# Attention and two MoE layers on one core: the split of the first experts' weights is moved between engines and later in time

**Profile.** The page is one execution under the profiler, slowest core; times in us unless marked ns, Lnnn a source line. Parts: engine busy times, 40 slices in busy tenths (PEclk is TensorE's granted clock), DMA queues, the critical chain, the costliest instruction groups (busy, mean ns, idle before and its releaser), DMA issues.

```text
span 675.4 us, 13023 instructions
## 1 busy us (share of the span) xinstructions
PE 641.2 (95%) x4265; PEld 551.9 (82%) x4266; DVE 283.6 (42%) x574; ACT 196.7 (29%) x420; POOL 376.6 (56%) x257
## 2 busy tenths in 40 slices
PE   6888788899999999999999999999999999999997
PEld 5777677797888888888888888788998998998996
DVE  4666776682122333223323312345364176056040
ACT  1334433402122122222212222234523435144212
POOL 3776776056469999999999996988030020000000
PEclk9999999979999999999999999999999999999999
DMA  9988886217934444444444443342021011100102
GB/s 300 360 259 271 266 269 196 54 51 217 334 105 138 140 155 123 129 152 140 139 133 133 146 148 95 100 139 55 27 79 48 16 32 64 48 1 14 49 1 79
DMA packets 59829, 87.85 MB, mean 130 GB/s; under 512 B 5568, under 2 KB 33120, under 8 KB 59680
## 3 DMA queue, kind: packets, MB, share of 16 engines
q1 hardware_dynamic: 41504, 63.97, 30.0%
q0 software_dynamic: 3440, 11.27, 5.8%
q10 hardware_dynamic: 14848, 12.08, 5.6%
HBM read 71.30 MB, written 17.84 MB: 132 GB/s over the span
## 4 chain that ended last, share of the span: by engine, by line
PE 88%; DVE 5%; issue 3%; ACT 2%; DMA 1%; POOL 0%; DVEq 0%; ACTq 0%; SPq 0%; POOLq 0%
PE ps L878 33%; PE ps L868 22%; PE ps L748 4%; PE ps L799 4%; PE ps L915 3%; PE ps L875 3%; PE ps L879 3%; PE ps L784 2%; PE ps L866 2%; PE ps L869 2%; PE ps L778 2%; PE ps L723 2%; PE ps L896 1%; PE ps L764 1%; PE ps L1056 1%
## 5 line engine op out<-in xcount | busy, mean ns | idle before, releaser
L648 POOL TENSOR_TENSOR w_lo<-stage,w_hi 128x1024 f32 x48 | 115.3, 2402 | 8.0 <-POOL w_hi L646 8.0
L646 POOL TENSOR_TENSOR w_hi<-stage,zero 128x1024 f32 x48 | 92.4, 1926 | 5.8 <-issue 5.8
L868 PE MATMUL ps<-w_lo,w_hi 128*128 128x288 f32 (+1 forms) x252 | 86.0, 341 | 0.0
L424 POOL TENSOR_TENSOR q_blocks<-q_in,consts_sb 64x512 f32<-64x512 f32 (+2 forms) x61 | 57.4, 941 | 38.7 <-PE ps L784 31.8
L878 PE MATMUL ps<-w_lo,ht_hi 128*128 x184 | 72.8, 395 | 0.0
L878 PE MATMUL ps<-w_lo,xt_hi 128*128 x184 | 72.7, 395 | 0.0
L1472 DVE TENSOR_TENSOR xt_lo<-ps,xt_hi 128x512 fp32r<-128x512 f32 x25 | 17.3, 692 | 119.8 <-ACT xt_hi L1144 119.8
L868 PE MATMUL ps<-w_hi 128*128 128x288 f32 (+1 forms) x189 | 64.6, 342 | 0.0
L868 PE MATMUL ps<-w_hi,w_lo 128*128 128x288 f32 (+1 forms) x189 | 64.6, 342 | 0.0
L878 PE MATMUL ps<-w_hi,ht_hi 128*128 x161 | 63.7, 396 | 0.0
L878 PE MATMUL ps<-w_hi,ht_lo 128*128 x161 | 63.6, 395 | 0.0
(11 more groups left out here) (207 smaller groups left out, 1488.6 us busy)
## 6 DMA issues: line engine op xcount, KB each, us to landing
stage<-in_w SPq DMA_DIRECT2D x64, 512.0 KB, 3.6
y_slots<-y_sb ACTq DMA_DIRECT2D x24, 256.0 KB, 2.3
q_in<-in_q_t SPq DMA_DIRECT2D x16, 288.0 KB, 3.1
k_in<-in_k_t SPq DMA_DIRECT2D x16, 288.0 KB, 3.6
x_rows<-x_sb ACTq DMA_DIRECT2D x16, 288.0 KB, 5.3
kn_in<-in_k_n SPq DMA_DIRECT2D x16, 256.0 KB, 4.5
v_in<-in_v_n SPq DMA_DIRECT2D x16, 256.0 KB, 4.4
out<-out_sb SPq DMA_DIRECT2D x16, 256.0 KB, 2.0
```

The lines of the kernel that those rows point to most:

```text
L424: return eng.tensor_tensor(q_blocks[d, u, h, t].rearrange("p (c t) -> p c t", c=n), q_in[d, u, t].rearrange("p (c t) -> p c t", c=n), q_de ...
L646: nc.gpsimd.tensor_tensor(hi, stage[:, j % HP, :], zero[:, 0:1].broadcast_to([P, PIECE]), ALU.add).then_inc(hi_done, 1)
L648: nc.gpsimd.tensor_tensor(lo, stage[:, j % HP, :], hi.bitcast(F32), ALU.subtract).then_inc(split_done, 1)
L868: nc.tensor.matmul(to, *p, start=False, stop=False)
```

**Old kernel.**

| what | value |
|---|---|
| time, median of 3 runs | 676.73 us (676.04 to 677.69) |
| profiled execution: its time, its span | 677.39 us, 675.4 us |
| TensorE busy (share of the span) | 641.2 us (95%) |
| VectorE, ScalarE, GpSimd busy | 283.6 (42%), 196.7 (29%), 376.6 us (56%) |
| TensorE busy from 60 to 100 us (attention) | 32.03 of 40 us |
| TensorE busy from 220 to 260 us (experts) | 40.00 of 40 us |
| GpSimd busy from 220 to 260 us | 38.50 of 40 us |

**Computes.**

```python
def _attn_ref(q, k, v):                      # decayed linear attention, no softmax
    scores = scale * np.matmul(q, k.transpose(0, 1, 3, 2))
    Dmat = np.where(rel >= 0, gamma[:, None, None] ** rel[None], 0.0)
    return np.matmul(scores * Dmat[None], v)

def _moe_ref(x, w_gate, w_local, w1, w2):    # one expert for each token
    logits = np.einsum('bsd,de->bse', x, w_gate)
    local_gate = 1.0 / (1.0 + np.exp(-np.einsum('bsd,de->bse', x, w_local).squeeze(-1)))
    for b in range(B):
        for s in range(S):
            e = argmax(logits[b, s]) if s == 0 or local_gate[b, s] < 0.5 else prev_e
            out[b, s] = p[e] * (np.maximum(x[b, s] @ w1[e], 0.0) @ w2[e])

def _moe2_ref(x, w_in, w_spatial, b_spatial, w_out):
    h = np.maximum(x @ w_in, 0.0)            # halves u and v; v is normalised
    v_s = np.einsum('ts,bsd->btd', w_spatial, v_n) + b_spatial[None, :, None]
    return (u * v_s) @ w_out
```

**Modification.** During attention VectorE makes no low parts. ScalarE scales k there, in place of GpSimd, and makes the high parts of pieces 0 to 3 alone, a quarter of a piece to a pair; GpSimd makes their low parts, a quarter to a pair. Of the other twelve pieces of experts 0 and 1, 4 to 11 get their high part from ScalarE and their low part from GpSimd, and 12 to 15 both from GpSimd, behind attention and between the gathers. The state sum gets two PSUM banks (one before), the scores two (three before); TensorE issues the state product ahead of the scores of two steps on, and starts scores when two of the four scalings of q are done.

```diff
-        score_ps = ps[0:R, 0:3, 0:2 * R]
+        score_ps = ps[0:R, 0:2, 0:2 * R]
-        state_ps = ps[:, 6, 0:DH]
+        state_ps = [ps[:, bank, 0:DH] for bank in (2, 6)]
+        BY_ACT_WHOLE = NP_E // 2
+        BY_POOL = 2 * NP_E - NP_E // 2
...
 def _(sp):
-                if n:
-                    weights_in(n - 1)
-            weights_in(NPAIRS - 1)
+                if n % 4 == 0:
+                    weights_in(n // 4)
+            for piece in range(BY_ACT_WHOLE, 2 * BY_ACT_WHOLE):
+                weights_in(piece)
+            for t in range(SURE, TILES):
+                sp.dma_start(y_slots[t * P:(t + 1) * P, :], no_rows).then_inc(y_filled, 16)
+            for piece in range(2 * BY_ACT_WHOLE, BY_POOL):
+                weights_in(piece)
...
-            for t in range(SURE, TILES):
-                sp.dma_start(y_slots[t * P:(t + 1) * P, :], no_rows).then_inc(y_filled, 16)
+            for piece in range(BY_POOL, 2 * NP_E):
+                weights_in(piece)
...
 def _(pool):
+            def quarter_lo(q):
+                n, part = q // 4, q % 4
+                t = slice(part * (PIECE // 4), (part + 1) * (PIECE // 4))
+                hi, lo = weights_of(n)
+                pool.wait_ge(hi_done, q + 1)
+                nc.gpsimd.tensor_tensor(lo[:, t], stage[:, n % HP, t], hi[:, t].bitcast(F32),
+                                        ALU.subtract).then_inc(quarter_done, 1)
+                pool.wait_ge(quarter_done, q + 1)
+                if part == 3:
+                    pool.sem_inc(split_done, 1)
+            def whole_lo(n, hi_made):
+                hi, lo = weights_of(n)
+                pool.wait_ge(hi_done, hi_made)
+                nc.gpsimd.tensor_tensor(lo, stage[:, n % HP, :], hi.bitcast(F32), ALU.subtract).then_inc(split_done, 1)
...
                         for h in range(2):
                             scale_q(nc.gpsimd, u, hp, h, RN - 1, RN).then_inc(q_scaled, 1)
                         pool.wait_ge(q_scaled, 4 * n + 4)
-                        pool.wait_ge(kn_here[u], 16 * (4 * i + 2 * half + hp // 2 + 1))
-                        nc.gpsimd.tensor_tensor(
-                            k_dec[:, u, :, :], kn_in[:, u, :, :],
-                            k_decay_c[:, hp:hp + 1, :].broadcast_to([R, RN - 1, P]), ALU.mult).then_inc(k_scaled, 1)
-                        pool.wait_ge(k_scaled, n + 3)
+                        quarter_lo(n - 1)
+            quarter_lo(NPAIRS - 1)
+            for n in range(BY_ACT_WHOLE, 2 * BY_ACT_WHOLE):
+                whole_lo(n, HI_QUARTERS + 2 * (n - BY_ACT_WHOLE) + 2)
             pool.wait_ge(slots_split, 1)
...
+            for t in range(4):
+                gather_x(t)
+            for t in range(4):
+                gathered(t)
+            for n in range(2 * BY_ACT_WHOLE, BY_POOL):
+                whole_lo(n, HI_QUARTERS + 2 * (n - BY_ACT_WHOLE) + 2)
+            for t in range(4, 8):
+                gather_x(t)
+            for t in range(4, 8):
+                gathered(t)
+            for n in range(BY_POOL, 2 * NP_E):
+                pool.wait_ge(stage_in[n % HP], 16 * (n // HP + 1))
+                hi, _ = weights_of(n)
+                nc.gpsimd.tensor_tensor(hi, stage[:, n % HP, :], zero[:, 0:1].broadcast_to([P, PIECE]), ALU.add).then_inc(hi_done, 1)
+                whole_lo(n, hi_count(n))
             AHEAD = 3
-            for t in range(TILES + AHEAD):
+            for t in range(8, TILES + AHEAD):
...
 def _(pe):
-                    pe.wait_ge(q_scaled, 4 * n + 4)
+                    pe.wait_ge(q_scaled, 4 * n + 2)
...
-                pe.wait_ge(state_ready, (RN - 1) * n + c + 2)
+                pe.wait_ge(state_ready, (RN - 1) * n + c + 1)
...
+                if c < RN - 1:
+                    state_of(i, b2, hp, c)
                 if m + 2 < len(STEPS):
                     scores(*STEPS[m + 2])
-                if c < RN - 1:
-                    state_of(i, b2, hp, c)
                 output(i, b2, hp, c)
...
 def _(act):
+            def scale_k(n, h):
+                b, hp, u = n // HP, n % HP, n % 2
+                d = slice(h * DH, (h + 1) * DH)
+                act.wait_ge(kn_here[u], 16 * (n // 2 + 1))
+                ins = nc.scalar.mul(k_dec[:, u, :, d], kn_in[:, u, :, d], k_decay_c[:, 2 * hp + h:2 * hp + h + 1])
...
-                if n and c >= 3:
-                    weights_hi(n - 1, c - 3)
+                if n + 1 < NPAIRS and c in (1, 3):
+                    scale_k(n + 1, c // 2)
+                if c == RN - 1:
+                    weights_hi(n // 4, n % 4, 4)
             rows_of(NPAIRS - 1, 0)
             rows_of(NPAIRS - 1, 1)
-            for part in range(2):
-                weights_hi(NPAIRS - 1, part)
+            for n in range(BY_ACT_WHOLE, 2 * BY_ACT_WHOLE):
+                for part in range(2):
+                    weights_hi(n, part, 2)
             act.wait_ge(less_ready, 1)
             nc.scalar.activation(r_exp[:, :, :], r_exp[:, :, :], ACT.Exp).then_inc(act_step, 1)
+            for n in range(2 * BY_ACT_WHOLE, BY_POOL):
+                for part in range(2):
+                    weights_hi(n, part, 2)
...
 def _(dve):
-                if c == 0 and n > 1:
-                    weights_lo(n - 2, 1)
-                if c == 4 and n:
-                    weights_lo(n - 1, 0)
-            weights_lo(NPAIRS - 2, 1)
...
-            for part in range(2):
-                weights_lo(NPAIRS - 1, part)
```

More of the change, by code:

```diff
@@ L49, in decay_tables @@
     q_decay = (ofrow.T[:, :, None] ** (i + 1)[None, None, :]) * scale
-    k_decay = ofrow[None, :, :] ** (C - 1 - i)[:, None, None]
+    k_decay = gamma[None, :] ** (C - 1 - i)[:, None]
     s_decay = ofrow.T ** C
@@ L110, in build @@
     add_const("k_decay", kd_np)
-    K_END = rows_const.shape[1]
     add_const("s_decay", sd_np)
@@ L288, in build @@
     q_decay_c = cc("q_decay").rearrange("r (a i) -> r a i", a=HP)
-    k_decay_c = cc("k_decay", R).rearrange("j (a r) -> j a r", a=HP)
+    k_decay_c = cc("k_decay", R)
     s_decay_c = cc("s_decay")
@@ L296, in build @@
         ps = ctx.enter_context(nc.psum_tensor("ps", [P, 8, BANK], F32))
-        score_ps = ps[0:R, 0:3, 0:2 * R]
+        score_ps = ps[0:R, 0:2, 0:2 * R]
         out_ps = ps[:, 3:5, 0:R]
         turn_ps = [ps[0:C, bank, 0:(NC // 2) * (P + G)].rearrange("p (c w) -> p c w", c=NC // 2) for bank in (5, 7)]
-        state_ps = ps[:, 6, 0:DH]
+        state_ps = [ps[:, bank, 0:DH] for bank in (2, 6)]
         q_decay_in = sem("q_decay_in")
-        k_decay_in = sem("k_decay_in")
         inside_in = sem("inside_in")
@@ L317, in build @@
         first_q = sem("first_q")
-        first_k = sem("first_k")
         q_scaled = sem("q_scaled")
@@ L333, in build @@
         split_done = sem("split_done")
+        quarter_done = sem("quarter_done")
         held = sem("held")
@@ L416, in build, with hi_count @@
         EARLY = 2
+        BY_ACT_WHOLE = NP_E // 2
+        BY_POOL = 2 * NP_E - NP_E // 2
+        HI_QUARTERS = 4 * BY_ACT_WHOLE
+        HI_BY_ACT = HI_QUARTERS + 2 * (BY_POOL - BY_ACT_WHOLE)
+        def hi_count(n):
+            return HI_BY_ACT + n - BY_POOL + 1
         STEPS = [(i, b2, hp, c) for i in range(B // 2) for b2 in range(2) for hp in range(HP) for c in range(RN)]
@@ L508, in _ @@
                     sp.wait_ge(first_q, 4)
-                    sp.wait_ge(first_k, 1)
                 sp.dma_start(q_in[:, u, :], q_t[ds(n, 1)].rearrange("a p s -> (a p) s")).then_inc(q_here[u], 16)
@@ L581, in _, with weights_of @@
             pool.sem_inc(split_done, HP)
-            pool.sem_inc(k_scaled, 3)
+            def weights_of(n):
+                return (w[:, n // NP_E, n % NP_E * PIECE:(n % NP_E + 1) * PIECE] for w in (w_hi, w_lo))
+            def quarter_lo(q):
[12 more added lines that the diff above has]
+                nc.gpsimd.tensor_tensor(lo, stage[:, n % HP, :], hi.bitcast(F32), ALU.subtract).then_inc(split_done, 1)
             nc.gpsimd.memset(lists_tok[:, :, :], 0.0).then_inc(slots_now, 1)
@@ L593, in _ @@
                         if n == 1:
-                            pool.wait_ge(decays_rest_in, 32)
+                            pool.wait_ge(decays_rest_in, 16)
                         pool.wait_ge(q_here[u], 16 * (4 * i + 2 * half + hp // 2 + 1))
@@ L599, in _ @@
                             scale_q(nc.gpsimd, 0, 0, 0, 0, EARLY).then_inc(q_scaled, 4)
-                            pool.wait_ge(k_decay_in, 16)
                             continue
@@ L623, in _, with gather_x, gathered @@
                 pool.wait_ge(x_stored[u], 16 * (BP // 2) + 1)
+            def gather_x(t):
+                nc.gpsimd.indirect_dma_start(xg[:, t, :], None, x_rows, bass.IndirectOffsetOnAxis(ap=slot_token[:, t:t + 1], axis=0)).then_inc(x_gather[t % 4], 16)
+            def gathered(t):
+                pool.wait_ge(x_gather[t % 4], 16 * (t // 4 + 1))
+                pool.sem_inc(x_gathered, 1)
+            for t in range(4):
[13 more added lines that the diff above has]
```

(49 more changed lines are left out.)

**Estimate beforehand.** GpSimd feeding the experts was the bound: 23.5 + 2 - 15 = 10.5 us late, half absorbed by 5.49 us of waiting; about 5 us late against some 3.5 us spare loses 1.5 us, forecast 678 us (671 to 685).

**Outcome.** The edit cost 3.8% of the run time.

The kernel became slower: 703.0 us (median of four runs, 702.3 to 705.46) against 677.2 (676.73 before a fourth run of it was added), a ratio of 1.0385 (95% interval 1.0349 to 1.0421). The span of the profiled execution is 700.5 us against 675.4.

The account below looks back on a forecast made before the run.

Parts of the forecast that it names:

- the direction: Whole kernel: slower by over 0.2% 0.45, within 0.2% 0.23, faster by over 0.2% 0.32.
- where the lateness would be paid: Last layer: GpSimd, 10.5 us late through expert 7, has half absorbed by 5.49 us of waiting; 1.5 us are lost.
- the third of its scalings: Last layer: GpSimd's third scaling, now ending near 449 us, some 3.5 us before TensorE wants it.
- experts with few tiles: Experts before the last layer: those with few tiles may meet their weights late; no size given.
- GpSimd's lateness at expert 2: Start of expert 2: GpSimd 10.5 us late, from 23.5 + 2 - 15.
- Three terms: Up to expert 2: attention ends 15 us earlier, routing slows by 2 us, first gather to expert 2 takes 23.5 more.
- What turns the pair in attention: Attention pair: GpSimd sets its period, estimated at 6.4 us in place of 7.4.
- GpSimd's loop of low quarter and scalings: Attention pair: low part about 0.7 us, then two q scalings, some 2.7 us, ahead of about 2 us of TensorE work.
- its hold on attention: Attention pair: TensorE idles 1.33 us for a state update queued behind VectorE's weight half; the change removes that.

**Why the prediction was wrong.**

The forecast was 678 us (671 to 685), slightly slower; 703.0 was measured against 677.2. The main cause of the loss is one wait of 27.18 us, in which TensorE stands at expert 2's first product until GpSimd has made the first four pieces of its weights, 25 us later than before. The engine was named rightly: GpSimd, which feeds the experts, got more work than attention won. So was the direction, with a chance of no more than 0.45. The size was off by 24 us.

- **The first step that failed: where the lateness would be paid.** The prediction let GpSimd run late through six experts and paid only at the end, where it had idled 5.49 us ahead of the last layer and TensorE had come 3.5 us after the third of its scalings there. But each expert's first product needs its own first four pieces. At expert 2 they were ready at 209.99 us and TensorE came at 211.50: 1.5 us were spare. The prediction named the danger (experts with few tiles) without a number, though both times stand in the trace of before. In the change nearly all of GpSimd's delay, 23.8 of 25.05 us, came through at this one place, and the 5.49 us of idle time at the end stayed as they were.
- **The second: GpSimd's lateness at expert 2 was put at 10.5 us and was 25.5.** Three terms made it, all on the bad side. Attention ends 8.8 us earlier, not 15: the pair took 6.69 us, not 6.4 (0.75 us won in each of 13 periods, 1.6 lost ahead of the first logits, which came at 23.77 us in place of 22.21, and 0.6 won at the end). From the end of attention to the first gather 5.3 us were lost, not 2. From the first gather to expert 2 it took 75.3 us, 29.0 more than before and not 23.5: the splits were sized well (27.2 us for 27), but all the rest of this stretch, gathers and waits, took 48.1 us, where the prediction had 43 and the kernel before 46.3. 6.2 + 3.3 + 5.5 us make the difference.
- **How much each is worth, by the numbers above.** With its own 10.5 us of lateness paid at expert 2, less the 1.5 spare, the prediction would have said some 9 us lost, 686 us; with the right lateness, paid at the end as it thought, some 16.5 us, 694 us. So the mis-sized lateness, 15 us, is the larger part of the miss; it takes both, and the 1.4 us of the clock, to come to 703.
- **What turns the pair in attention was named wrongly.** GpSimd's loop of low quarter and scalings was expected to set the period. The chain of waits in the trace goes through ScalarE: it copies the rows of x (0.90 us) and issues their store (0.31 us), and only then scales k, for which TensorE waits 0.58 us; GpSimd idles 2.49 us in the pair. No run tested this reading. That VectorE's weight halves (the low parts, which it made half a piece at a time) were its hold on attention was right: with all the rest of the attention change made and the halves left there, a pair took 7.62 us and the kernel 679.5, 2 more than before.
- **The cost of GpSimd's splits is shown.** With the eight pieces of expert 1 split by ScalarE and VectorE in place of GpSimd the kernel took 683.8 us, 19.2 less than the change, and with the two stops, in which GpSimd waits for four gathers to land, taken out as well 676.0, 27 less, at a ratio of 0.9978 (0.9958 to 0.9998) to the kernel before. Leaving GpSimd's part of those splits out altogether, with the stops kept, gave 689.6: GpSimd then waited 8.46 us for a load that the splits had covered, so a chain can't be shortened by the whole of one link when another runs beside it.
- **The clock was left out.** For about 2 us behind its wait TensorE had a granted clock of 0.50, the lower level; its first products took 0.63 us in place of 0.40, and the first tile 1.4 us longer.
- **The routing's loss is GpSimd's hold on VectorE.** The change puts four low parts on GpSimd beside the routing; three VectorE steps then ended with GpSimd's instructions, and two of them took 1.83 and 2.27 us in place of 0.18. With the four low parts left out, the steps took 0.18 us again and the time fell by 5.2 us, to 697.8.

The Trainium skill states this hold in "SBUF — State Buffer", section "Who interferes with whom": a VectorE instruction with two SBUF inputs contends with a GpSimd instruction that reads SBUF, and whoever comes second is blocked until the other is done. The trace agrees: the held steps have two SBUF inputs and end where a GpSimd step of 2.4 us ends, while the reduction, with one, took its usual 0.35 us. The Trainium skill's "GPSIMD Engine Reference" says in section "Key points" that VectorE is about twice as fast for elementwise work; here a whole low part took 2.40 us on GpSimd and, in the kernel that gave it to VectorE, 1.23 us there.

**What to carry to other kernels.**

When work is moved to the engine that feeds the main one, find each place where the main engine takes its product, and compare the end of the one with the start of the other, place by place: the smallest of these distances is the allowance (1.5 us here), not the idle time at the end of the stage (5.49 us). Time won or lost ahead of both engines moves both and leaves these distances as they are: with 6 us won in the routing, TensorE's wait stayed at 27 us. Work on a chain can also cover a transfer, whose wait comes up once the work is taken away: 27 us of splits, left out alone, brought 13.4 us. So a suspect on such a chain is worth reading twice, taken away alone and with the other suspects gone.

**What the runs showed of the hardware.**

A VectorE step of 24 columns, 0.18 us by itself, took up to 2.27 us beside GpSimd's 2.4 us steps, and one of 192 columns 2.45: here such a hold cost by the length of the other engine's instruction, not by the size of one's own. It goes the other way too: while VectorE split whole pieces, the issue of a gather by GpSimd took up to 1.97 us in place of 0.95. And GpSimd's four scalings of q took 3.38 us in place of 4.06 once VectorE made no weight halves; with the rest of the attention change made and the halves kept, they took 4.07.
